# Earlier start of the first weight units, and products with v in the order high parts, low parts

## The diff under test

The splits of the first three units move from tick 23 to tick 22, on ScalarE behind the other splits of that tick and on GpSimd behind the chunk of x and the row flags. All three are split in that one tick; the new list `FIRST_UNITS` is not used. `unit_start` runs in ticks 23, 25 and 28 instead of 25, 26 and 28, ahead of `times_v`, and the filler products end with tick 22 instead of tick 24 (tick 24 had none). In the prologue ScalarE normalises before it splits x and k, GpSimd does the chunk of x before the row flags, and VectorE does the low parts of the probabilities before those of x. In the main loop ScalarE splits the probabilities before q. `times_v` does the products of the high parts first and waits for the low parts behind them.

```diff
--- before.py
+++ after.py
@@ -76,7 +76,8 @@
 HEAD_TILES = sum(JOBS[tile.job].block == 0 for tile in TILES)
 LEAD = HEAD_TILES + 5
 TICKS = LEAD + len(BLOCKS) * SLOTS + 1
-START_TICKS = [HEAD_TILES + ahead for ahead in (1, 2, 4)]
+FIRST_UNITS = [5 + 2 * unit for unit in range(3)]
+START_TICKS = [HEAD_TILES + ahead for ahead in (-1, 1, 4)]
 BUSY_SLOTS = 58
 
 
@@ -443,16 +444,16 @@
                     for t in MASK_AT[tick]:
                         if t < HEAD_TILES:
                             lead_sum(t)
+                    for chunk in CHUNK_AT[tick]:
+                        if chunk < PAIRS - 1:
+                            lead_x(chunk)
                     for p in MASK_AT[tick]:
                         empty_rows(p)
-                    if tick == LEAD - 6:
+                    if tick == LEAD - 7:
                         for unit in range(3):
                             lower_unit(unit)
                     for h in SPLIT_QK_AT[tick]:
                         lower_qk(h)
-                    for chunk in CHUNK_AT[tick]:
-                        if chunk < PAIRS - 1:
-                            lead_x(chunk)
                     for h in SPLIT_V_AT[tick]:
                         lower_v(h)
                 else:
@@ -563,25 +564,25 @@
 
             for tick in range(TICKS):
                 if tick < LEAD:
-                    if tick == LEAD - 6:
-                        for unit in range(3):
-                            upper_unit(unit)
                     for h in CORR_AT[tick]:
                         correction(h)
                     for t in UPPER_AT[tick]:
                         upper_prob(t)
                     for t in EXP_AT[tick]:
                         exponent(t)
+                    for h in SPLIT_Q_AT[tick]:
+                        upper_q(h)
                     for h in SPLIT_V_AT[tick]:
                         upper_v(h)
-                    for h in SPLIT_Q_AT[tick]:
-                        upper_q(h)
+                    if tick == LEAD - 7:
+                        for unit in range(3):
+                            upper_unit(unit)
+                    for t in NORM_AT[tick]:
+                        normalise(t)
+                    for chunk in CHUNK_AT[tick]:
+                        upper_x(chunk)
                     for h in SPLIT_K_AT[tick]:
                         upper_k(h)
-                    for chunk in CHUNK_AT[tick]:
-                        upper_x(chunk)
-                    for t in NORM_AT[tick]:
-                        normalise(t)
                 else:
                     before = slot_of(tick - 1)
                     if before and before[2] == 1 and before[3] > FC and before[3] % 2:
@@ -607,10 +608,10 @@
                     before = slot_of(tick - 1)
                     if before and before[3] < FC:
                         upper_g(before[0], before[1], before[3])
+                    for t in UPPER_AT[tick]:
+                        upper_prob(t)
                     for h in SPLIT_Q_AT[tick]:
                         upper_q(h)
-                    for t in UPPER_AT[tick]:
-                        upper_prob(t)
 
         @block.vector
         def _(dve):
@@ -746,11 +747,11 @@
                         add_halves(h)
                     for t in SHARE_AT[tick]:
                         share(t)
+                    for t in LOWER_AT[tick]:
+                        lower_prob(t)
                     for chunk in CHUNK_AT[tick]:
                         if chunk >= PAIRS - 1:
                             lower_x(chunk)
-                    for t in LOWER_AT[tick]:
-                        lower_prob(t)
                     for t in MASK_AT[tick]:
                         mask(t)
                 else:
@@ -818,18 +819,20 @@
             def times_v(h):
                 job, x = JOBS[h // 2], h % 2
                 size = slice(0, job.length)
-                pe.wait_ge(p_lo_ready, FINAL_TILE[h] + 1)
+                pe.wait_ge(p_hi_ready, FINAL_TILE[h] + 1)
                 pe.wait_ge(v_lo_ready, h + 1)
                 if h:
                     pe.wait_ge(x_raw_ready, h)
+                for j in range(FULL):
+                    nc.tensor.matmul(pv[:, size], v_st[:, x, j], p_hi[:, x, j + 1, size], start=(j == 0), stop=False)
                 if job.block == 0:
-                    for part in (p_hi, p_lo):
-                        nc.tensor.matmul(pv[:, size], v_st[0:REM, x, FULL], part[0:REM, x, 0, size],
-                                         start=(part is p_hi), stop=False)
+                    nc.tensor.matmul(pv[:, size], v_st[0:REM, x, FULL], p_hi[0:REM, x, 0, size], start=False, stop=False)
+                pe.wait_ge(p_lo_ready, FINAL_TILE[h] + 1)
+                if job.block == 0:
+                    nc.tensor.matmul(pv[:, size], v_st[0:REM, x, FULL], p_lo[0:REM, x, 0, size], start=False, stop=False)
                 else:
-                    nc.tensor.matmul(pv[:, size], v_st[:, x, FULL], p_hi[:, x, 0, size], start=True, stop=False)
+                    nc.tensor.matmul(pv[:, size], v_st[:, x, FULL], p_hi[:, x, 0, size], start=False, stop=False)
                 for j in range(FULL):
-                    nc.tensor.matmul(pv[:, size], v_st[:, x, j], p_hi[:, x, j + 1, size], start=False, stop=False)
                     last = nc.tensor.matmul(pv[:, size], v_st[:, x, j], p_lo[:, x, j + 1, size], start=False,
                                             stop=(j == FULL - 1))
                 last.then_inc(pv_ready, 1)
@@ -887,15 +890,15 @@
                         score_tile(t)
                     for t in TURN_AT[tick]:
                         turn(t)
-                    if 0 < tick < START_TICKS[0] and not VALUE_AT[tick]:
-                        keep_busy(5)
                     for g in range(EARLY):
                         if tick == START_TICKS[g]:
                             unit_start(g)
+                    if 0 < tick < START_TICKS[0] and not VALUE_AT[tick]:
+                        keep_busy(5)
+                    if 0 < tick < START_TICKS[0] and not VALUE_AT[tick]:
+                        keep_busy(3)
                     for h in VALUE_AT[tick]:
                         times_v(h)
-                    if 0 < tick < START_TICKS[0] and not VALUE_AT[tick]:
-                        keep_busy(3)
                 else:
                     for t in SCORE_AT[tick]:
                         score_tile(t)
```

## What the kernel has to compute

```python
scores = q @ k.T / 8                                  # 576 x 576 for each of 32 heads
scores = where(scores >= rowmax(scores) - tau, scores, -1e9)
attn = exp(scores - rowmax(scores)); attn /= attn.sum() + 1e-9
x = (attn @ v)                                        # heads side by side: 2304 x 512
h = x @ w_in;  y = (h * clip(h + 3, 0, 6) / 6) @ w_out      # 512 -> 2048 -> 512
h = y @ w2_in; out = (max(h, 0) ** 2) @ w2_out              # 512 -> 2048 -> 512
```

## Baseline

| what | before |
|---|---|
| time, median of 3 | 1100.78 us (1100.62 to 1100.8) |
| profiled execution: its time, its span | 1101.04 us, 1099.2 us |
| busy share: TensorE / ScalarE / VectorE / GpSimd | 98% / 71% / 65% / 61% |
| TensorE busy between 20 and 60 us | 40.0 of 40.0 us |
| TensorE busy between 60 and 80 us | 18.97 of 20 us |
| TensorE busy between 80 and 100 us | 17.36 of 20 us |
| TensorE busy between 100 and 120 us | 19.36 of 20 us |
| TensorE in the chain that ended last | 92% of the span |
| granted clock of TensorE | 1.00 in every slice |

### One profiled run, no edit

How to read it: one execution, slowest core, us unless ns; L and a number is a source line. 1 busy time by engine, 2 the same in 40 slices (tenths; PEclk the granted TensorE clock), 3 DMA queues, 4 the chain that set the end, 5 groups by cost and what they waited for, 6 DMA issues and landing times.

```text
span 1099.2 us, 18390 instructions
## 1 busy us (share of the span) xinstructions
PE 1081.9 (98%) x5920; PEld 960.0 (87%) x5920; DVE 719.1 (65%) x1757; ACT 778.6 (71%) x1370; POOL 674.3 (61%) x831
## 2 busy tenths in 40 slices
PE   7998999999999999999999999999999999999998
PEld 6888999999888888888888888888888888899998
DVE  6986778877576877683758676755666766433422
ACT  6997797978677878684858786866676766455543
POOL 4667677777566567665565666664655554466564
PEclk9999999999999999999999999999999999999999
DMA  4224443554534444435333344343433222344442
GB/s 152 68 63 136 138 133 111 153 153 134 152 105 119 112 117 120 129 107 148 111 109 121 110 113 118 114 142 112 117 110 104 81 80 74 111 136 126 127 128 88
DMA packets 76848, 128.62 MB, mean 117 GB/s; under 512 B 8656, under 2 KB 26064, under 8 KB 76752
## 3 DMA queue, kind: packets, MB, share of 16 engines
q1 hardware_dynamic: 76464, 127.24, 39.9%
q10 hardware_dynamic: 288, 0.20, 0.1%
HBM read 122.68 MB, written 4.72 MB: 116 GB/s over the span
## 4 chain that ended last, share of the span: by engine, by line
PE 92%; DVE 4%; ACT 2%; issue 1%; POOL 1%; DMA 0%; SPq 0%; ACTq 0%; DVEq 0%; POOLq 0%
PE bank L838 23%; PE bank L840 23%; PE bank L839 23%; PE scores L803 7%; PE turned L815 5%; PE pv L832 3%; PE pv L833 3%; PE bank L882 2%; PE turned L813 1%; DVE top L628 1%; DVE prob L643 1%; PE pv L830 1%; DMA k_raw<-k_in 0%; PE bank L803 0%; PE pv L827 0%
## 5 line engine op out<-in xcount | busy, mean ns | idle before, releaser
L416 POOL TENSOR_TENSOR w_lo<-w_raw,w_hi 128x512 fp32r<-128x512 f32 x320 | 413.2, 1295 | 188.3 <-ACT w_hi L498 183.6
L838 PE MATMUL bank<-x_hi,w_hi 128*128 128x512 f32 (+1 forms) x640 | 239.4, 374 | 1.5 <-DVE g_lo L704 0.6
L838 PE MATMUL bank<-g_hi,w_hi 128*128 128x512 f32 (+1 forms) x640 | 238.2, 372 | 0.1
L498 ACT ACTIVATE w_hi<-w_raw 128x512 fp32r<-128x512 f32 x320 | 199.7, 625 | 53.2 <-PE bank L840 53.1
L840 PE MATMUL bank<-x_hi,w_lo 128*128 128x512 f32 (+1 forms) x640 | 236.0, 369 | 0.0
L839 PE MATMUL bank<-x_lo,w_hi 128*128 128x512 f32 (+1 forms) x640 | 235.9, 369 | 0.0
L840 PE MATMUL bank<-g_hi,w_lo 128*128 128x512 f32 (+1 forms) x640 | 235.9, 369 | 0.0
L839 PE MATMUL bank<-g_lo,w_hi 128*128 128x512 f32 (+1 forms) x640 | 235.6, 368 | 0.0
L628 DVE TENSOR_REDUCE top<-scores 128x1 f32<-128x576 f32 x132 | 99.9, 757 | 107.2 <-PE scores L803 106.0
L520 ACT ACTIVATE p_hi<-turned 128x640 fp32r<-128x640 f32 x144 | 101.7, 706 | 74.6 <-PE turned L815 72.5
L504 ACT ACTIVATE prob<-scores,edge 128x576 f32<-128x576 f32 x132 | 97.8, 741 | 66.5 <-DVE edge L636 65.5
(11 more groups left out here) (74 smaller groups left out, 1736.1 us busy)
## 6 DMA issues: line engine op xcount, KB each, us to landing
w_raw<-weights SPq DMA_DIRECT2D x320, 256.0 KB, 2.7
k_raw<-k_in SPq DMA_DIRECT2D x64, 288.0 KB, 2.8
v_raw<-v_in SPq DMA_DIRECT2D x64, 160.0 KB, 2.2
yT<-y_out SPq DMA_DIRECT2D x12, 256.0 KB, 3.2
q_raw<-q_in SPq DMA_DIRECT2D x15, 192.0 KB, 2.9
q_raw<-q_in SPq DMA_DIRECT2D x16, 160.0 KB, 2.9
q_raw<-q_in SPq DMA_DIRECT2D x16, 128.0 KB, 2.8
q_raw<-q_in SPq DMA_DIRECT2D x16, 96.0 KB, 2.7
```

The source lines that it names most:

```text
L416: nc.gpsimd.tensor_tensor(w_lo[:, slot], w_raw[:, slot], f32(w_hi[:, slot]), ALU.subtract).then_inc(w_lo_ready, 1)
L498: nc.scalar.activation(w_hi[:, slot], w_raw[:, slot], ACT.Copy).then_inc(w_hi_ready, 1)
L838: nc.tensor.matmul(out, w_hi[:, slot, i], moving_hi, start=first, stop=False)
```

## Measured

The kernel needs nearly the same time, 0.35% more.

| | median | range | runs |
|---|---|---|---|
| before | 1100.62 us | 1100.51 to 1100.8 | 7 |
| after | 1104.55 us | 1103.65 to 1105.2 | 7 |

The ratio is 1.0035, with a 95% interval of 1.0025 to 1.0045: slower by 3.9 us, and the whole interval lies above the 0.2% bound. The profiled execution took 1104.18 us with a span of 1102.4 us (before: 1101.04 and 1099.2 us), so this trace has 3.1 to 3.2 us of the loss to show. The runs of the changed kernel also spread more, over 1.5 us instead of 0.3 us, and the spread follows the clock: the three executions with a mean granted clock of 0.998 took 1103.65 to 1104.18 us, the four with 0.997 took 1104.55 to 1105.2 us. The profiled one is of the first kind, so in the other four the clock was low for longer than its trace shows; where, no trace says.

The account below looks back on a forecast made before the run. TensorE was taken to set the time almost throughout. 1100.78 us before, plus 1.3 us for the last head's later products and 0.1 us for order swaps, gave 1102.2 us, range 1100.0 to 1104.5 us.

Parts of the forecast that it names:

- The wait was forecast right: Prologue, TensorE: idle about 4 us from about 77.0 us, first unit's products at about 81.1, tile 21's transpose at about 82.8.
- strongest way to slower: After the 4 us idleness: clock sinks, some 3 us of work slowed, about 1.5 us more, 1103.7 us; slower overall 0.33.
- the slow score products after the idle start: Evidence for the sinking clock: after the idle start a pair of score products took 0.82 us against 0.43 us warm.
- what comes back of the delay: Tile 21's transpose in the prologue: 1.6 us of its delay is unit 0's own work, no longer done later.
- the last head's products: End of the prologue, TensorE: done 1.3 us later than before, following the next two tiles through transpose, high part and low part.
- the swaps: Main loop: swaps of order have slack; an estimate of 0.1 us for them all.
- Little behind absorbed the delay: Behind the last head's products: nothing absorbs the 1.3 us delay, since TensorE stays the limit.
- High parts first: Last head's products: start on high parts alone instead of waiting as at 87.41 us; counted within the 1.3 us.

## Review

### Why the prediction was right in its mechanism and too low in its likeliest case

**The main cause.** The first unit's nine products were put into TensorE's queue 4.13 us ahead of their weights. The three weight splits were moved only one tick, to a place on GpSimd where they start at 79.49 us, because the third chunk of x, which GpSimd does first, is itself held back by ScalarE's part of the splits. While TensorE waits, everything behind it waits too, and its clock sinks. With the splits moved far ahead instead (one in each of ticks 5, 7 and 9) and the products as early as in the change, the kernel took 1098.82 us, 5.7 us less than 1104.55 us and 0.17% less than before (ratio 0.9983, 0.9974 to 0.9992). With the wait made longer, 5.64 us, it took 1106.4 us.

**The wait was forecast right.** The prediction had TensorE idle from 77.0 to 81.1 us and the transpose of tile 21, which stands behind the nine products, at 82.8 us, 1.7 us after their start. The products came at 80.81 us after 4.13 us. The transpose came at 83.72 us, 2.91 us after their start, and the 1.2 us more are the clock: with filler products in the wait it came 1.67 us after.

**The step that failed: the clock was kept out of the sum.** The prediction named a sunken clock as its strongest way to slower, at 1.5 us and 1103.7 us, and forecast 1102.2 us without it. It came: a granted clock of 0.57 from 81 to 85 us, unit 0's products 0.32 instead of 0.17 us apart. With filler products put into the same wait, and nothing else, the clock stayed at 1.00 in the profiled execution and the kernel took 1102.82 us, so the clock carried 1.73 us. Some 1.3 us of it belong to the one fall that the trace shows: that is what lies between the three executions of the changed kernel with a mean granted clock of 0.998 (median 1103.98 us) and the seven with fillers at 1.000 (1102.69 us). In the other four of the changed kernel the clock was 0.997, low for longer. So the price was about right; the term belonged in the sum. Its ground was thin, though: the slow score products after the idle start show in their durations alone, for the windows view gives a granted clock of 1.00 there too (6.9 to 12 us).

**A second term was mis-sized: what comes back of the delay.** Without the clock's part the kernel was 2.1 us slower than before, where the prediction had 1.3 us for the last head's products and 0.1 us for the swaps. It took the 1.6 us of unit 0's products off the delay in full, since they are no longer done later. The traces of the kernel before (first line) and of the kernel with fillers (the other two) show that most of that did not come back:

```profile
85.04 0.27 PE L813 MATMUL turned<-ident,prob 128*64 128x128 f32 x1 [0.17 <-DVE p_lo L661]
```

```profile
87.62 0.27 PE L814 MATMUL turned<-ident,prob 128*64 128x128 f32 x1 [0.39 <-DVE p_lo L662]
...
89.12 0.96 PE L827 MATMUL pv<-p_hi,v_st 128*128 128x384 f32 x4 [0.79 <-ACT p_hi L521]
```

From the transpose of tile 21 to the end of the last head's products it was 9.52 us before (79.92 to 89.44 us) and 9.12 us with fillers (82.24 to 91.36 us): 0.4 us back instead of 1.6. Before, the products of one unit stood ahead of tile 23's transpose and those of the next behind it, and TensorE waited 0.17 and 0.41 us at the ends of them. With unit 0 done early, the next unit's products stand ahead of that transpose and none behind it, and TensorE waits 0.39 us for a low part and 0.79 us for the high part of tile 23. Another 0.2 us went into the last head's products themselves, 2.03 us before and 2.24 us after: the new order goes to 64 rows and back between products of 128 rows, with 0.25 us of issue at each step. (At the other heads the step before the first product, 0.17 us, is gone in exchange.) The main loop then gave back some tenths, which were not followed.

**A second cost was there and covered.** The prediction gave the swaps of order in the main loop slack, and that held: with products and GpSimd's splits put back and all other orders kept, the kernel took 1100.26 us, no different from before. But the move of GpSimd's splits ahead of the last tile's total was not priced. With the products put back and the splits left there, the kernel still took 1103.37 us, 2.7 us above the kernel before: an operation on 128 numbers, queued behind 3.75 us of weights, held VectorE's reciprocal for 3.41 us, and the low part of tile 21 behind it. In the changed kernel both waits run at the same time behind the same splits, so the two do not add up: with GpSimd's splits put back and the products left early, the total was on time, the wait grew to 5.64 us, and the kernel took 1106.4 us. In the changed kernel the low part of tile 21 waited 1.82 us longer for its high part than for the reciprocal.

**Little behind absorbed the delay**, as forecast: 3.50 us at the first tile of block 1, 3.08 us at 400 us, 3.2 us at the end of the span. TensorE is busy for 98% of the span, and a delay at the start of the main loop is carried to the end.

**High parts first** did what was expected of it at one place: the last head's products waited 0.79 us for the high part, and not for the low part behind it. No run took it out alone. An estimate from the changed kernel's trace: the low part there ended 0.8 us after these products started (90.69 + 0.82 us against 90.71 us), and the new order cost 0.2 us, so some 0.6 us, once, since in the main loop the products are scheduled two ticks behind the low parts.

The measured 1104.55 us stands 0.05 us above the upper end of the forecast range, 1100.0 to 1104.5 us. No change had been given 0.54 and slower by over 0.2%, which came, 0.33; that the range reached as far as 1104.5 us was owed to the clock as a named rival.

### What to carry to other kernels

Work that is moved ahead in one engine's queue has to be moved ahead in the queues of all engines that feed it, by as much: ask of each moved operation when its last input is there, and look at what stands behind it, because an in-order engine holds that too. Before a long operation is put one place forward on a helper engine, look for the short ones it passes: an operation on 128 numbers, delayed by 3.3 us, was the difference between 1100.26 and 1103.37 us. Where TensorE must wait, an idle stretch can cost more than its length, here 1.7 us on top, and products that nobody reads took that part back. And work that is moved ahead of its old place does not come back in full there, where it had filled waits: here 0.4 of 1.6 us.

### What was not expected of the hardware

The clock also sank where the last wait was short. In the kernel with the splits in ticks 5, 7 and 9, TensorE waited 1.44 us at 91.4 us and the next score products ran slowly; windows view (window, length, TensorE's busy time and instructions, granted clock, DMA share, GB/s):

```profile
90.00:92.80 2.80, 1.30 (x6) 1.00 0.33 118
92.80:96.50 3.70, 3.62 (x15) 0.54 0.30 64
96.50:100.00 3.50, 3.50 (x23) 1.00 0.47 129
```

The same place in the kernel before, with a wait of 1.43 us and the same products ahead of it, kept 1.00:

```profile
92.00:94.70 2.70, 1.30 (x6) 1.00 0.80 266
94.70:98.00 3.30, 2.61 (x17) 1.00 0.24 67
```

In the kernel with only the products put back, TensorE waited 2.19 us at 82.4 us and the clock stayed at 1.00 as well. All seven profiles have the wait of 1.43 to 1.45 us ahead of these score products, behind the same six products; behind it the clock fell in three (the third is the kernel that took 1106.4 us, 0.54 from 100.08 to 103.8 us) and stayed at 1.00 in four, that of the changed kernel among them. So within one core and nearly the same work the length of the last wait did not decide it, and the loss can fall on a place that a change does not touch. It also differs between executions of one kernel: the mean granted clock was 0.998 in three of the ten executions behind 1098.82 us and in three of the ten behind 1100.26 us, the profiled one (0.50 from 94.1 to 97.5 us in the second) among them each time, and 1.000 in the others. What decides it was not tried. It cost little here: 1098.87 to 1099.13 us at 0.998 against 1098.57 to 1098.94 us at 1.000, so neither median rests on it.

The traces of the changed kernel and of the experiments run 0.3 to 0.6 us ahead of that of the kernel before at 73 us. As much is there at the start already: ScalarE's first split of k, which waits for its load, begins at 5.62 to 5.90 us in them and at 6.18 us in the trace of before.
